# Attention with routed experts and a gated MLP: mask add and row maximum as one VectorE instruction per head

## The chip, the cores and the metric

One core of a Trainium2 chip runs the whole kernel. The metric is the device time of one execution in microseconds, the median of several runs. TensorE is called PE in the profile, VectorE DVE, ScalarE ACT, GpSimd POOL and SyncE, which issues most transfers, SP.

## The reference, cut to what matters

Three layers follow each other, on 2 x 768 = 1536 tokens: attention of 8 heads of 64, a layer in which each token goes to one of 8 experts, and a gated MLP. The change touches the attention alone. Each query sees the keys less than 16 positions away and, beside them, one summary key (the maximum over 32 keys) for each of the 24 blocks of its sequence:

```python
k_sum = k.reshape(B, H, nb, block, D).max(axis=3)          # block 32
v_sum = v.reshape(B, H, nb, block, D).mean(axis=3)
mask_l = np.abs(pos[:, None] - pos[None, :]) < window       # window 16
scores_s = scale * np.einsum('bhsd,bhnd->bhsn', q, k_sum) + np.log(block)
scores_l_m = np.where(mask_l, scale * (q @ k.T), -1000000000.0)
scores_all = np.concatenate([scores_l_m, scores_s], axis=-1)
scores_all = scores_all - np.max(scores_all, axis=-1, keepdims=True)
a = np.exp(scores_all)
a = a / (np.sum(a, axis=-1, keepdims=True) + 1e-09)
return np.matmul(a, np.concatenate([v, v_sum], axis=2))
```

## The kernel before

**Tiles and groups.** The tokens are cut into 12 tiles of 128, six of each batch. A tile of queries needs 160 neighbouring keys (its own 128 and 16 on either side) and 24 summary keys: 184 scores in a row. Two heads make a group; a tile has four groups, so there are 48 (`g`), and `gs` is the group's number in its tile, from which its buffers follow. `bias` holds, for each of the 12 tiles, a mask of 128 x 184: zero inside the band, -1e9 outside it and where the sequence ends, log 32 at the summaries. GpSimd makes it at the start, as one of its constants; `consts_made` tells VectorE that they are there.

**A group's way over the engines.** TensorE forms the scores of both heads in one bank (`scores`, L846; the two banks alternate). VectorE adds the bias into `probs` (L1180), waits for its own add, and reduces to the negated maximum of each row (L1183). ScalarE takes the exponential of each head in place, with the negated maximum as its bias, and sums the row beside it (`exps`, L583). TensorE turns the probabilities, 368 columns padded to 384, in three blocks (`turn_probs`, L854). VectorE copies them out of the bank into `p_t` (`pt_copy`, L1188), and TensorE multiplies them with the values (`outputs`, L863 to L866).

**Order of the work.** Every engine has its instructions in a fixed order, written out by hand, and semaphores hold them together. A step `c` of tile `n` (c from 1 to 4, group g = 4n + c) has on TensorE: the turn of group g + 1, the scores of group g + 3, the outputs of group g. Beside them stand, at c = 1, the turn of the finished tile before (`turn_attended`, L875), and at c = 3 its gate logits (L881) and the turn of the queries two tiles on (L808). VectorE has in the same step the copy of group g + 1 and the bias and maximum of group g + 3; at the end of a tile it divides by the row sums (`x_copy`, L1193, L1195, L1201) and writes `x_tile`, which SyncE stores. ScalarE has the exponentials of group g + 3, at c = 2 the copy `x_t` of the turned tile, at c = 4 the logits and the copy of the turned queries into `q_t`, which also scales them.

**The first tiles hold more.** Tiles 0 to 3 also prepare the keys of the second batch: `turn_k_half` on TensorE, `kt_copy` on ScalarE (L554), the maxima over 32 keys on VectorE (`sum_keys`, L1158), and the spreading of the neighbours and summaries on GpSimd. Before tile 0 and between tiles 2 and 3 TensorE forms the mean values of one batch (`sum_v`, L815 to L827), some 9 us each.

**Loops.** Tiles 0 to 3, 10 and 11 are written out. Tiles 4 to 9 are a hardware loop of three rounds with two tiles each, on TensorE, ScalarE and VectorE; there the tile's number is a register, as is the value that VectorE waits for in `x_copy` at the even tile (`stored`).

**Behind the attention.** VectorE works out the routing (L1235 to L1296), GpSimd gathers the tokens of each expert's block, SyncE loads the weights of the first expert, and TensorE runs 13 blocks and then the MLP.

Of the kernel before, what the change touches and what calls it, by code (L numbers as in the profile page):

```python
# [5 lines left out]
ALU = mybir.AluOpType  # L6
ACT = mybir.ActivationFunctionType
AX = mybir.AxisListType
F32 = mybir.dt.float32
# [5 lines left out]
P = 128  # L15
WINDOW = 16
SPAN = 32
LOG_SPAN = 3.4657359027997265
MASKED = -1.0e9
EPS = 1.0e-9  # L20


def attention_moe_gated_mlp(nc, q, k, v, w_gate, w_out_gate, w1, w2, w2_gate, w2_val, w2_out, out):
    B, H, S, D = q.shape
# [4 lines left out]
    NT = N_TOK // P  # L29
    TB = S // P  # L30
# [3 lines left out]
    LOC = P + 2 * WINDOW  # L34
    NKEY = LOC + NSUM


    HK = 3 * P // 2
# [11 lines left out]
    SCALE = float(D) ** -0.5  # L50
# [9 lines left out]
    with ctx:  # L60
        def sb(name, shape, dt=F32, scope=ctx):
            return scope.enter_context(nc.sbuf_tensor(name, shape, dt))

        def sem(name):
            return ctx.enter_context(nc.semaphore(name))


        bank = [ctx.enter_context(nc.psum_tensor(f"bank{i}", [P, 512], F32)) for i in range(8)]
# [37 lines left out]
        base = sb("base", [P, E], F32)  # L106
# [17 lines left out]
        att = ExitStack()  # L124
# [7 lines left out]

        mean_w = [sb(f"mean_w{i}", [P, 2 * NSUM + 4], F32, att) for i in range(3)]
        mean_end = sb("mean_end", [32, NSUM], F32, att)
        bias = sb("bias", [P, NT, NKEY], F32, att)
        q_in = [sb(f"q_in{i}", [P, DM], F32, att) for i in range(2)]
        q_t = [sb(f"q_t{i}", [P, H, P], F32, att) for i in range(2)]
        probs_p = [sb(f"probs{i}", [P, 2 * HK], F32, att) for i in range(4)]
        probs = [t[:, :].rearrange("p (h j) -> p h j", h=2)[:, :, 0:NKEY] for t in probs_p]
        neg_max = [sb(f"neg_max{i}", [P, 2], F32, att) for i in range(4)]  # L140
# [59 lines left out]
        q_turned = sem("q_turned")  # L200
        qt_ready = sem("qt_ready")
        qk_done = sem("qk_done")
        bias_added = sem("bias_added")
        max_done = sem("max_done")
        exp_done = sem("exp_done")
        p_turned = sem("p_turned")
# [222 lines left out]
        def _(pool):  # L429
            count = [0]  # L430

            def step(ins):
                count[0] += 1
                ins.then_inc(pool_step, 1)
                pool.wait_ge(pool_step, count[0])
# [3 lines left out]
                               pattern=[[-1, P]], channel_multiplier=1).then_inc(ident_made, 1)  # L439
            for ins in (pool.memset(ones[:, :], 1.0), pool.memset(before[:, :], 1.0), pool.memset(upto[:, :, :], 1.0),  # L440
                        *(pool.memset(m[:, :], 1.0 / SPAN) for m in mean_w), pool.memset(mean_end[:, :], 0.0),
                        pool.memset(bias[:, :, 0:LOC], 0.0), pool.memset(bias[:, :, LOC:NKEY], LOG_SPAN)):
                count[0] += 1
                ins.then_inc(pool_step, 1)
            pool.wait_ge(pool_step, count[0])

            for m, offset in zip(mean_w, (-WINDOW, KM - WINDOW - P, KM - WINDOW)):
                step(pool.affine_select(out=m[:, :], in_=m[:, :], compare_op=ALU.is_ge, fill=0.0, base=20 * SPAN + offset,
                                        pattern=[[-SPAN, 2 * NSUM + 4]], channel_multiplier=1))
                step(pool.affine_select(out=m[:, :], in_=m[:, :], compare_op=ALU.is_ge, fill=0.0,  # L450
                                        base=SPAN - 1 - offset - 20 * SPAN, pattern=[[SPAN, 2 * NSUM + 4]],
                                        channel_multiplier=-1))
            step(pool.memset(mean_end[0:WINDOW, NSUM - 1:NSUM], 1.0 / SPAN))

            local = bias[:, :, 0:LOC]
            step(pool.affine_select(out=local, in_=local, compare_op=ALU.is_ge, fill=MASKED, base=-1,
                                    pattern=[[0, NT], [1, LOC]], channel_multiplier=-1))
            step(pool.affine_select(out=local, in_=local, compare_op=ALU.is_ge, fill=MASKED, base=2 * WINDOW - 1,
                                    pattern=[[0, NT], [-1, LOC]], channel_multiplier=1))

            for b in range(B):
                step(pool.memset(bias[:, b * TB, 0:WINDOW], MASKED))
                step(pool.memset(bias[:, b * TB + TB - 1, LOC - WINDOW:LOC], MASKED))
            step(pool.affine_select(out=before[:, :], in_=before[:, :], compare_op=ALU.is_gt, fill=0.0, base=0,
                                    pattern=[[1, P]], channel_multiplier=-1))
            step(pool.affine_select(out=upto[:, :, :], in_=upto[:, :, :], compare_op=ALU.is_ge, fill=0.0, base=0,
                                    pattern=[[1, E], [-1, E]], channel_multiplier=0))
# [76 lines left out]
        def _(act):  # L544
# [25 lines left out]
            def qt_copy(n, i):  # L570

                act.wait_ge(q_turned, n + 1)
                for half in range(2):
                    rows = slice(64 * half, 64 * half + 64)
                    copy(q_t[i][rows, :, :].rearrange("p (a two) c -> p a two c", two=2)[:, :, half, :],
                         bank[3][rows, :].rearrange("p (a c) -> p a c", c=P), scale=SCALE).then_inc(qt_ready, 1)

            def exps(g, gs, n_par):

                act.wait_ge(max_done, g + 1)  # L580
                for hh in range(2):
                    head = 2 * (gs % 4) + hh
                    act.activation(probs[gs % 4][:, hh, :], probs[gs % 4][:, hh, :], ACT.Exp,  # L583
                                         bias=neg_max[gs % 4][:, hh:hh + 1],
                                         accum_out=row_sum[n_par][:, head:head + 1]).then_inc(exp_done, 1)

# [14 lines left out]
            for g in range(3):  # L601
                exps(g, g, 0)
# [179 lines left out]
        def _(pe):  # L782
# [108 lines left out]
            for g in range(3):  # L891

                pe.wait_ge(kall_ready, 3 * (g + 1))
                if g == 2:

                    pe.wait_ge(bias_added, 1)
                scores(0, g, 0)
            turn_probs(0, 0)
            turn_probs(1, 1)
# [227 lines left out]
        def _(dve):  # L1127
            count = [0]

            def step(*both):  # L1130

                for ins in both:
                    count[0] += 1
                    ins.then_inc(dve_step, 1)
                dve.wait_ge(dve_step, count[0])
# [38 lines left out]
                dve.tensor_tensor(w_lo[i][2][:, :], stage[i][2][:, :], w_hi[i][2][:, :].bitcast(F32),  # L1174
                                  ALU.subtract).then_inc(o_lo, 1)

            def bias_max(g, gs, n):

                dve.wait_ge(qk_done, g + 1)
                dve.tensor_tensor(probs[gs % 4][:, :, :], bank[gs % 2][:, 0:2 * HK].rearrange("p (h j) -> p h j", h=2)[:, :, 0:NKEY],  # L1180
                                  bias[:, bass.ds(n, 1), :].to_broadcast([P, 2, NKEY]), ALU.add).then_inc(bias_added, 1)
                dve.wait_ge(bias_added, g + 1)
                dve.tensor_reduce(neg_max[gs % 4][:, :], probs[gs % 4][:, :, :], AX.X, ALU.max, negate=True)\  # L1183
                    .then_inc(max_done, 1)

            def pt_copy(g, gs):
                dve.wait_ge(p_turned, g + 1)
# [24 lines left out]
            def tile(n, u, stored, last=0, units={}):  # L1212
                for c in range(1, 5):
                    if last != 2 or c < 3:
                        pt_copy(4 * n + c + 1, c + 1)
                    if last != 2:
                        bias_max(4 * n + c + 3, c + 3, n + (c + 3) // 4)
                    if c in units and units[c] % 2:
                        sum_keys(HP + units[c] // 2)
                x_copy(n, u, stored)  # L1220
# [2 lines left out]
            tile(1, 1, None, units=K_UNITS[1])  # L1223
            tile(2, 0, 16, units=K_UNITS[2])
            tile(3, 1, 16, units=K_UNITS[3])
            with dve.Fori(2, NT // 2 - 1) as j:
                for u in range(2):
                    tile(2 * j + u, u, 16 * j)
            tile(NT - 2, 0, 8 * (NT - 2), last=1)
            tile(NT - 1, 1, 8 * (NT - 2), last=2)  # L1230

# [232 lines left out]
```

## Time and profile before

| | |
|---|---|
| median of 3 runs | 676.35 us (676.35 to 676.73) |
| profiled execution, span | 672.4 us |
| median less that span | 3.95 us |
| TensorE busy | 610.8 us, 91% of the span |
| VectorE, ScalarE, GpSimd busy | 317.4, 257.5, 52.8 us |
| granted TensorE clock, mean | 0.969 of full speed |

The span runs from the first to the last instruction of one profiled execution; the time of a run also holds what lies around it, and the profiled execution's own time is the span and that part, for which the table has the difference to the median. Busy time is the sum over an engine's instructions. Several engines are busy at once, so the sums say nothing of the order; for that the chain that ended last and the instructions in order of time are read. A matmul's length is modelled and overlaps the next one; the distance between two starts is what the engine really took.

### The profile page before, as it was taken

The page shows a single profiled execution, that of the slowest core. Times are in us where ns is not written, and L with a number is a line of the kernel's source. Part 1 is how long each engine was busy: PE and PEld are TensorE (multiplying, and loading weights), DVE is VectorE, ACT ScalarE, POOL GpSimd, SP SyncE. Part 2 cuts the span into 40 slices and gives each one's busy share as a digit, 9 for nine tenths or more (in the row PEclk, how much of TensorE's full clock was granted, in tenths as well). Part 3 has the DMA queues.
Part 4 walks back from the last instruction along what each step waited for, and adds up shares of the span by engine and source line. Part 5 has one row for each costly group of instructions (what it writes and reads, how often), then busy time and mean ns, then how long its engine had stood idle before and what let it go on. Part 6 is the DMA issues. An engine that isn't in the chain of part 4 may idle for free.

```text
span 672.4 us, 9866 instructions
## 1 busy us (share of the span) xinstructions
PE 610.8 (91%) x3104; PEld 500.4 (74%) x3105; DVE 317.4 (47%) x583; ACT 257.5 (38%) x559; POOL 52.8 (8%) x107
## 2 busy tenths in 40 slices
PE   3888989993579999999958999999999999999997
PEld 3387589983458888888846888888888888888885
DVE  6367388775643543273213534343534343433332
ACT  5376265562332442352203334333333333333331
POOL 7121200000201112111110000000000000000000
PEclk9999999996689999999996999999999999999999
DMA  7763122111681351111108333333533333533301
GB/s 184 166 156 116 32 64 59 50 44 41 223 301 50 127 199 62 36 42 41 47 27 261 95 94 95 94 94 95 156 94 95 94 95 94 157 94 94 95 16 62
DMA packets 90696, 67.86 MB, mean 101 GB/s; under 512 B 32112, under 2 KB 75120, under 8 KB 90672
## 3 DMA queue, kind: packets, MB, share of 16 engines
q1 hardware_dynamic: 86704, 57.32, 29.5%
q0 software_dynamic: 2240, 7.08, 3.1%
q10 hardware_dynamic: 1728, 3.15, 1.3%
q8 instruction: 14, 0.23, 0.2%
q14 instruction: 10, 0.08, 0.0%
HBM read 58.10 MB, written 9.70 MB: 101 GB/s over the span
## 4 chain that ended last, share of the span: by engine, by line
PE 79%; DVE 7%; ACT 5%; DMA 5%; issue 3%; DVEq 1%; SPq 0%; POOLq 0%
PE bank L1076 10%; PE bank L1077 10%; PE bank L1078 10%; PE bank L1089 5%; PE bank L1087 5%; PE bank L1088 5%; PE bank L1026 4%; PE bank L1028 4%; PE bank L1027 4%; PE bank L1007 3%; PE bank L1006 3%; PE bank L1005 3%; PE bank L846 2%; ACT probs L583 2%; DVE probs L1180 2%
## 5 line engine op out<-in xcount | busy, mean ns | idle before, releaser
L1393 DVE TENSOR_TENSOR hid<-bank,sig 128x512 f32<-128x512 f32 x36 | 24.9, 691 | 144.2 <-PE bank L1078 144.2
L1076 PE MATMUL bank<-x_hi,w_hi_g 128*128 128x512 f32 x144 | 58.2, 404 | 0.9 <-DVE x_lo L1386 0.9
L1078 PE MATMUL bank<-x_hi,w_lo_g 128*128 128x512 f32 x144 | 57.8, 402 | 0.0
L583 ACT ACTIVATE probs<-probs,neg_max 128x184 f32<-128x184 f32 x96 | 42.1, 439 | 40.5 <-DVE neg_max L1183 40.2
L1077 PE MATMUL bank<-x_lo,w_hi_g 128*128 128x512 f32 x144 | 57.7, 400 | 0.0
L1089 PE MATMUL bank<-w_hi_o,hid_lo 128*128 128x512 f32 x144 | 57.0, 396 | 0.0
L1087 PE MATMUL bank<-w_hi_o,hid_hi 128*128 128x512 f32 x144 | 57.0, 396 | 0.0
L1077 PE MATMUL bank<-x_lo,w_hi_v 128*128 128x512 f32 x144 | 57.0, 396 | 0.0
L1088 PE MATMUL bank<-w_lo_o,hid_hi 128*128 128x512 f32 x144 | 56.9, 395 | 0.0
L1078 PE MATMUL bank<-x_hi,w_lo_v 128*128 128x512 f32 x144 | 56.8, 395 | 0.0
L1076 PE MATMUL bank<-x_hi,w_hi_v 128*128 128x512 f32 x144 | 56.7, 394 | 0.0
L546 ACT ACTIVATE w_hi_g<-stage_g 128x512 fp32r<-128x512 f32 x36 | 22.8, 632 | 74.0 <-PE bank L1078 74.0
L720 ACT ACTIVATE sig<-bank 128x512 f32<-128x512 f32 x36 | 21.5, 598 | 74.7 <-PE bank L1078 74.7
L1026 PE MATMUL bank<-w_hi,h_hi 128*128 x104 | 42.6, 409 | 2.0 <-DVE h_lo L1314 1.7
L1005 PE MATMUL bank<-w_hi,xe_hi 128*128 128x512 f32 x104 | 42.5, 409 | 1.8 <-DVE xe_lo L1307 1.8
L846 PE MATMUL bank<-k_all,q_t 128*128 128x184 f32 (+1 forms) x192 | 38.2, 322 | 3.9 <-ACT q_t L546 2.6
L1188 DVE COPY p_t<-bank 128x384 f32<-128x384 f32 x48 | 26.5, 552 | 31.6 <-PE bank L854 31.5
L1028 PE MATMUL bank<-w_hi,h_lo 128*128 x104 | 41.3, 397 | 0.0
L1027 PE MATMUL bank<-w_lo,h_hi 128*128 x104 | 41.2, 396 | 0.0
L1007 PE MATMUL bank<-w_hi,xe_lo 128*128 128x512 f32 x104 | 41.1, 396 | 0.0
L1006 PE MATMUL bank<-w_lo,xe_hi 128*128 128x512 f32 x104 | 41.1, 395 | 0.0
L546 ACT ACTIVATE w_hi_o<-stage_o 128x512 fp32r<-128x512 f32 x36 | 22.7, 631 | 39.9 <-PE bank L1089 39.9
(192 smaller groups left out, 1200.7 us busy)
## 6 DMA issues: line engine op xcount, KB each, us to landing
stage_g<-in_moe_w_gate_dram SPq DMA_DIRECT2D x36, 256.0 KB, 3.4
stage_v<-in_moe_w_val_dram SPq DMA_DIRECT2D x36, 256.0 KB, 3.7
stage_o<-in_moe_w_out_dram SPq DMA_DIRECT2D x36, 256.0 KB, 2.7
w_raw<-in_moe_w_dram SPq DMA_DIRECT2D x6, 1024.0 KB, 5.4
w_raw<-in_moe_w_dram SPq DMA_DIRECT2D x3, 2048.0 KB, 9.5
q_in<-in_q_dram SPq DMA_DIRECT2D x12, 256.0 KB, 3.2
k_raw<-in_k_dram SPq DMA_DIRECT2D x6, 512.0 KB, 6.2
x_tokens<-x_tile SPq DMA_DIRECT2D x12, 256.0 KB, 2.2
```

Source lines behind the costliest of these rows:

```text
L1005: pe.matmul(bank[half][:, :], xe_hi[:, kk, :], hi, start=(kk == 0), stop=False)
L1006: pe.matmul(bank[half][:, :], xe_hi[:, kk, :], lo, start=False, stop=False)
L1007: last = pe.matmul(bank[half][:, :], xe_lo[:, kk, :], hi, start=False, stop=(kk == KD - 1))
L1026: pe.matmul(bank[5][:, :], h_hi[:, kk, :], hi, start=(kk == 0), stop=False)
L1027: pe.matmul(bank[5][:, :], h_hi[:, kk, :], lo, start=False, stop=False)
L1028: last = pe.matmul(bank[5][:, :], h_lo[:, kk, :], hi, start=False, stop=(kk == KF - 1))
L1076: pe.matmul(bank[w][:, :], w_hi[u][w][:, cols], x2_hi[:, tg, kk, :], start=(kk == 0), stop=False)
L1077: pe.matmul(bank[w][:, :], w_hi[u][w][:, cols], x2_lo[:, tg, kk, :], start=False, stop=False)
L1078: last = pe.matmul(bank[w][:, :], w_lo[u][w][:, cols], x2_hi[:, tg, kk, :], start=False, stop=(kk == KD - 1))
L1087: pe.matmul(bank[2 + t][:, :], hid_hi[u][:, rows], w_hi[u][2][:, :], start=start, stop=False)
L1088: pe.matmul(bank[2 + t][:, :], hid_hi[u][:, rows], w_lo[u][2][:, :], start=False, stop=False)
L1089: last = pe.matmul(bank[2 + t][:, :], hid_lo[u][:, rows], w_hi[u][2][:, :], start=False, stop=stop)
```

## The change

The add and the reduction of a group (368 elements each) become two instructions, one for each head, of 184 elements. Each adds the mask to the scores, writes the sum to `probs` and the minimum over the row to `neg_max`. So that the minimum is the negated maximum, the scores are negated: the copy of the queries scales by `-SCALE`, the mask's signs are turned, and the exponential gets `scale=-1.0`. The minimum starts from 3.0e38. `bias` has three masks (first tile of a sequence, middle, last) instead of one for each tile, and its `kind` is chosen when the program is written; for that the loop over tiles 4 to 9 on VectorE is written out. The loops of TensorE and ScalarE stay. The semaphore between add and reduction is gone, and TensorE's third score product waits for the first maximum where it waited for the first add.

```diff
+FAR = 3.0e38
...
-        bias = sb("bias", [P, NT, NKEY], F32, att)
+        bias = sb("bias", [P, 3, NKEY], F32, att)
...
-                        pool.memset(bias[:, :, 0:LOC], 0.0), pool.memset(bias[:, :, LOC:NKEY], LOG_SPAN)):
+                        pool.memset(bias[:, :, 0:LOC], 0.0), pool.memset(bias[:, :, LOC:NKEY], -LOG_SPAN)):
...
-            step(pool.affine_select(out=local, in_=local, compare_op=ALU.is_ge, fill=MASKED, base=-1,
-                                    pattern=[[0, NT], [1, LOC]], channel_multiplier=-1))
+            step(pool.affine_select(out=local, in_=local, compare_op=ALU.is_ge, fill=-MASKED, base=-1,
+                                    pattern=[[0, 3], [1, LOC]], channel_multiplier=-1))
...
-            for b in range(B):
-                step(pool.memset(bias[:, b * TB, 0:WINDOW], MASKED))
-                step(pool.memset(bias[:, b * TB + TB - 1, LOC - WINDOW:LOC], MASKED))
+            step(pool.memset(bias[:, 0, 0:WINDOW], -MASKED))
+            step(pool.memset(bias[:, 2, LOC - WINDOW:LOC], -MASKED))
...
-                         bank[3][rows, :].rearrange("p (a c) -> p a c", c=P), scale=SCALE).then_inc(qt_ready, 1)
+                         bank[3][rows, :].rearrange("p (a c) -> p a c", c=P), scale=-SCALE).then_inc(qt_ready, 1)
...
-                    act.activation(probs[gs % 4][:, hh, :], probs[gs % 4][:, hh, :], ACT.Exp,
+                    act.activation(probs[gs % 4][:, hh, :], probs[gs % 4][:, hh, :], ACT.Exp, scale=-1.0,
...
-                    pe.wait_ge(bias_added, 1)
+                    pe.wait_ge(max_done, 1)
...
-            def bias_max(g, gs, n):
-
+            def bias_max(g, gs, t):
                 dve.wait_ge(qk_done, g + 1)
-                dve.tensor_tensor(probs[gs % 4][:, :, :], bank[gs % 2][:, 0:2 * HK].rearrange("p (h j) -> p h j", h=2)[:, :, 0:NKEY],
-                                  bias[:, bass.ds(n, 1), :].to_broadcast([P, 2, NKEY]), ALU.add).then_inc(bias_added, 1)
-                dve.wait_ge(bias_added, g + 1)
-                dve.tensor_reduce(neg_max[gs % 4][:, :], probs[gs % 4][:, :, :], AX.X, ALU.max, negate=True)\
-                    .then_inc(max_done, 1)
+                kind = 0 if t == 0 else 2 if t == TB - 1 else 1
+                for hh in range(2):
+                    ins = dve.tensor_tensor_reduce(probs[gs % 4][:, hh, :], bank[gs % 2][:, hh * HK:hh * HK + NKEY],
+                                                   bias[:, kind, :], 1.0, FAR, ALU.add, ALU.min,
+                                                   neg_max[gs % 4][:, hh:hh + 1])
+                ins.then_inc(max_done, 1)
...
-                        bias_max(4 * n + c + 3, c + 3, n + (c + 3) // 4)
+                        bias_max(4 * n + c + 3, c + 3, (n + (c + 3) // 4) % TB)
...
-            with dve.Fori(2, NT // 2 - 1) as j:
-                for u in range(2):
-                    tile(2 * j + u, u, 16 * j)
+            for n in range(4, NT - 2):
+                tile(n, n % 2, 8 * (n - n % 2))
```

## Rows read from the trace of the kernel before

**Rows 1.** The page: the span, the engines' busy time, the chain that ended last.
```profile
span 672.4 us, 9866 instructions
...
PE 610.8 (91%) x3104; PEld 500.4 (74%) x3105; DVE 317.4 (47%) x583; ACT 257.5 (38%) x559; POOL 52.8 (8%) x107
...
PE 79%; DVE 7%; ACT 5%; DMA 5%; issue 3%; DVEq 1%; SPq 0%; POOLq 0%
```

**Rows 2.** Busy time by engine, then clock, DMA share, GB/s: steady attention, routing.
```profile
120.00:140.00 20.00, 19.14 (x157) 18.65 (x157) 15.37 (x33) 13.03 (x47) 0.00 (x0) 1.00 0.20 52
160.00:165.00 5.00, 0.00 (x0) 0.00 (x0) 4.55 (x26) 0.00 (x0) 0.00 (x0) 0.50 0.00 2
```

**Rows 3.** VectorE in order of time, tiles 5 to 7: start us, length us, instruction.
```profile
112.67 0.54 DVE L1180 TENSOR_TENSOR probs<-bank,bias 128x368 f32<-128x368 f32 x1
113.25 0.54 DVE L1183 TENSOR_REDUCE neg_max<-probs 128x2 f32<-128x368 f32 x1
...
113.89 0.20 DVE L1195 RECIPROCAL row_inv<-row_eps 128x8 f32<-128x8 f32 x1
114.29 0.69 DVE L1201 TENSOR_TENSOR x_tile<-bank,row_inv 128x512 f32<-128x512 f32 x1 [0.20 <-DVE row_inv L1195]
...
115.36 0.53 DVE L1180 TENSOR_TENSOR probs<-bank,bias 128x368 f32<-128x368 f32 x1
...
122.86 0.20 DVE L1195 RECIPROCAL row_inv<-row_eps 128x8 f32<-128x8 f32 x1
123.10 0.69 DVE L1201 TENSOR_TENSOR x_tile<-bank,row_inv 128x512 f32<-128x512 f32 x1
```

**Rows 4.** ScalarE in order of time, the same stretch.
```profile
116.50 0.45 ACT L583 ACTIVATE probs<-probs,neg_max 128x184 f32<-128x184 f32 x1 [1.71 <-DVE neg_max L1183]
116.85 0.19 ACT L583 ACTIVATION_READ_ACCUMULATOR probs<-probs,neg_max 128x1 f32 x1
```

**Rows 5.** TensorE in order of time, the same stretch.
```profile
112.86 0.39 PE L866 MATMUL bank<-v_last,p_t 120*128 x2
113.08 0.50 PE L854 MATMUL bank<-ident,probs 128*128 128x128 f32 x3
...
114.44 0.39 PE L866 MATMUL bank<-v_last,p_t 120*128 x2
115.13 0.63 PE L875 MATMUL bank<-ident,x_tile 128*128 128x128 f32 x4 [0.30 <-DVE x_tile L1201]
...
116.94 0.39 PE L866 MATMUL bank<-v_last,p_t 120*128 x2
117.53 0.55 PE L854 MATMUL bank<-ident,probs 128*128 128x128 f32 x3 [0.20 <-ACT probs L583]
```

**Rows 6.** Waits of TensorE, 84 to 152 us: us in total, times, longest.
```profile
PE bank L854 <- ACT probs L583: 1.9, 7, 0.6
PE bank L875 <- DVE x_tile L1201: 1.7, 4, 0.8
```

**Rows 7.** The chain that ended last, tiles 0 to 4: start us, us, what.
```profile
20.47 0.98 ACT probs L583 x4
...
52.14 0.97 ACT probs L583 x4
...
85.18 0.97 ACT probs L583 x4
```

**Rows 8.** GpSimd in order of time, its last constant.
```profile
12.45 0.14 POOL L476 IOTA iota_me<- 128x8 f32 x1
```

**Rows 9.** VectorE in order of time, routing: short instructions.
```profile
162.07 0.32 DVE L1259 TENSOR_TENSOR le_blk<-le_blk,used 1x168 f32<-1x168 f32 x1
...
163.25 0.17 DVE L1264 TENSOR_SCALAR slot_i<-slot_i 128x12 int32<-128x12 int32 x1
163.34 0.17 DVE L1265 TENSOR_SCALAR slot_i<-slot_i 128x12 int32<-128x12 int32 x1
```

**Rows 10.** The chain that ended last, behind the attention.
```profile
179.23 8.22 DMA w_raw<-in_moe_w_dram
```

More of the change, by code:

```diff
@@ L202, in attention_moe_gated_mlp @@
         qk_done = sem("qk_done")
-        bias_added = sem("bias_added")
         max_done = sem("max_done")
@@ L455, in _ @@
             local = bias[:, :, 0:LOC]
-            step(pool.affine_select(out=local, in_=local, compare_op=ALU.is_ge, fill=MASKED, base=-1,
-                                    pattern=[[0, NT], [1, LOC]], channel_multiplier=-1))
-            step(pool.affine_select(out=local, in_=local, compare_op=ALU.is_ge, fill=MASKED, base=2 * WINDOW - 1,
-                                    pattern=[[0, NT], [-1, LOC]], channel_multiplier=1))
-            for b in range(B):
-                step(pool.memset(bias[:, b * TB, 0:WINDOW], MASKED))
-                step(pool.memset(bias[:, b * TB + TB - 1, LOC - WINDOW:LOC], MASKED))
+            step(pool.affine_select(out=local, in_=local, compare_op=ALU.is_ge, fill=-MASKED, base=-1,
+                                    pattern=[[0, 3], [1, LOC]], channel_multiplier=-1))
+            step(pool.affine_select(out=local, in_=local, compare_op=ALU.is_ge, fill=-MASKED, base=2 * WINDOW - 1,
+                                    pattern=[[0, 3], [-1, LOC]], channel_multiplier=1))
+            step(pool.memset(bias[:, 0, 0:WINDOW], -MASKED))
+            step(pool.memset(bias[:, 2, LOC - WINDOW:LOC], -MASKED))
             step(pool.affine_select(out=before[:, :], in_=before[:, :], compare_op=ALU.is_gt, fill=0.0, base=0,
```

## The prediction

> **What bounds the kernel now.** I read the page first. TensorE is busy 91% of the span, VectorE 47%, and 79% of the chain that ended last lies on TensorE [rows 1]. So a cheaper VectorE instruction is worth nothing where TensorE is fed. The changed lines run in the attention, from 18 to 152 us, and there the reader has to look at the few places where TensorE waits. In the steady part TensorE is busy 19.14 of 20 us at the full clock, 2.4 GHz [rows 2]; what is left is small, but VectorE stands behind almost all of it.
>
> The stretch in order of time shows how. Take one tile, four head pairs, 112 to 121 us. The scores of the last pair end, VectorE adds the bias at 112.67 and reduces at 113.25, and goes on to the row sums and to x_tile, which starts at 114.29 and lasts 0.69 [rows 3]. TensorE needs x_tile for the turn at 115.13. Its block before that, the last of the outputs, started at 114.44; where nothing waits the next block starts 0.22 behind it (112.86, 113.08). So TensorE stood 0.69 - 0.22 = 0.47 us [rows 5]. Next on VectorE: add at 115.36 [rows 3], exp at 116.50 [rows 4], the turn of the probabilities on TensorE at 117.53 behind a block of 116.94: 0.59 - 0.22 = 0.37 us lost [rows 5]. Both stalls hang on one chain, scores, add, maximum, x_tile, add, maximum, exp. The next tile loses less at its first stall, 0.31 (the same reading one tile later): there x_tile starts 0.24 behind the reciprocal's start, here 0.40 behind it [rows 3]. That 0.16 is the wait on x_stored with the loop's register as its value, on even tiles only. A pair of tiles loses 0.47 + 0.37 + 0.31 + 0.37 = 1.52 us, and there are three such pairs. The waits list has the same places, seven on exp and four on x_tile, with less time, since the modelled ends of matmuls cover part of each gap [rows 6].
>
> In tiles 0 to 4 the chain that ended last leaves TensorE and goes over VectorE and ScalarE again and again; its exps at 20.47, 52.14 and 85.18 are three of nine places of this kind [rows 7].
>
> **What the change removes and adds.** Before, a group has one add over 368 elements and one reduction over 368, 0.54 us each; the reduction waits for the add. The pair occupies VectorE 0.58 + 0.46 = 1.04 us (the next instruction starts about 0.08 before the end of the one before it, as 163.25 and 163.34 show with 0.17 each [rows 9]). From the start of the add to the start of exp it is 116.50 - 115.36 = 1.14 us [rows 3, 4].
>
> After, a group has two fused instructions of 184 elements. None is in this trace, so I bound it. A two-input instruction takes 0.32 us for 168 elements [rows 9] and 0.54 for 368 [rows 3], about 0.34 for 184. *Cheapest:* each head costs just that, 0.26 until the next may start, a pair 0.52, and 0.26 + 0.34 + 0.03 = 0.63 to the start of exp. *Dearest:* a head costs as much as an add and a reduction of its own with the wait between, 0.38 + 0.26 = 0.64, a pair 1.28. *Between:* ScalarE's exp with a sum beside it shows a second row, the read of the accumulator, 0.19 us long and 0.35 behind the start [rows 4]. If VectorE does the like, with its short instruction of 0.17 that the next follows in 0.09 [rows 9], a head takes 0.26 + 0.09 = 0.35, a pair 0.70, and exp starts 0.35 + 0.26 + 0.17 + 0.03 = 0.81 us behind the first. I take this, as ScalarE's row is the nearest to an instruction that also reduces. So each group frees VectorE 1.04 - 0.70 = 0.34 us sooner and lets exp start 1.14 - 0.81 = 0.33 us sooner.
>
> The Trainium skill has a rule of the same kind (VectorE: DVE Perf Modes, Two Vector instructions with no wait between them): an op that also writes its accumulator counts as two instructions. No row of this case shows it for VectorE; without the read the sum would be that of the cheapest case.
>
> **The sum, place by place.** *Start:* group 1's exp begins at 20.47. It will follow group 0's, which can start at 18.32 (VectorE is then free of the key maxima) + 0.81 and holds ScalarE 0.88: 20.0. That is 0.44 us, and the value sums on TensorE start that much sooner. TensorE's third score product now waits for the first maximum, not for the first add: 0.24 later, but still ahead of VectorE's need for it. *Tiles 0 to 4:* eight times the chain passes from one group's scores over its maximum to exp, and behind it a copy of keys or queries or the next turn: once in tile 0, twice in tile 1 (through a key maximum to exp at 52.14 [rows 7]), three times in tile 2, twice in tile 3 up to exp at 85.18. Eight times 0.33 is 2.64. Read like the stalls above, TensorE's own work leaves 0.87, 0.65 and 0.80 for the double places, so 0.66 is cut in none by more than 0.01. *Tiles 4 to 10:* the chain of an odd tile gains 0.34 + 0.33 = 0.67 against stalls of 0.68; that of an even tile 0.16 more, since the unrolled code waits on a constant: 0.83 against 0.84. Three pairs give 4.5. *End:* at 150.09 the turn waits longer for x_tile (0.8 us is the longest wait [rows 6]); it gains 0.34, and nothing is gained behind it. Together 0.44 + 2.64 + 4.5 + 0.34 = 7.9 us.
>
> *Costed at nothing:* the smaller bias. GpSimd's constants end at 12.6 us [rows 8] and VectorE comes to the first score at 18.32, held by the key maxima; they would have to be 5.7 us later to matter. The signs in the copy of q and in exp alter no count and no size. The unrolled loop adds straight code on VectorE; tiles 0 to 3 are straight code already and the trace shows no stall for instructions there. *What is late next:* TensorE itself. Gate logits, query copy and p_t copy all have 0.5 us or more of room in the steady tile.
>
> *Does it reach the end?* Behind the attention the chain is routing on VectorE, the gathers, the load of 2 MB of weights, 8.22 us [rows 10], then TensorE. All of it is issued only once routing is done, so the whole tail moves. The result: the profiled span of 672.4 less 7.9 is 664.5. The median of the runs is 3.95 above that span, so 676.35 - 7.9 = 668.45, say 668.5.
>
> **Rivals.** *The accumulator is dearer (0.17).* If each head holds VectorE 0.43 and exp starts 0.97 behind the first, both gains are halved to about 0.18: start 0.25, eight places 1.4, steady tiles 6 x 0.35 + 3 x 0.16 = 2.6, end 0.2, in all 4.4 us: 672. For it: an unknown instruction; against it: nothing in the rows asks for 0.08 more.
>
> *The fusion saves no time (0.10).* The instruction takes both inputs and the running minimum at half the rate: 184 elements cost what 368 do, 0.54, a pair occupies 0.46 + 0.09 + 0.46 + 0.09 = 1.10. Or the cost goes by instructions, and there are two before and two after. Either way the chain keeps its length and only the loop's constant wait gives up to 3 x 0.16: 676. Against it: 0.32 for 168 elements and 0.54 for 368 say that time goes by elements [rows 3, 9]. Two rules of the Trainium skill stand on this side. VectorE: DVE Perf Modes (Rules for kernel authors) says not to fuse for speed and to lower the number of operations instead; by it the count of two stays and the gain is nil. The Vector Engine (DVE) Microarchitecture Reference (Points that are easy to get wrong) says that a scalar-tensor-tensor form with two SBUF sources that are not bf16 runs at half rate; here one source is in PSUM, so it asks for nothing here if it holds by the letter.
>
> *Slower (0.07).* A head holds VectorE longer than 0.52 us, half of today's 1.04: from there each place above turns into a loss. At the dearest, 0.64 a head, a pair occupies 1.28 and exp starts about 0.27 later than today: start 0.5, eight places 2.2, steady 6 x 0.51 - 0.5 = 2.6, end 0.2: 5.5 us slower, 682. For it: the unknown again; against it: one instruction would have to cost as much as the two that it replaces.
>
> *The gain is made and given back (0.04).* TensorE idles through routing and is granted 0.50, the level of 1.2 GHz, there [rows 2]; where the higher one returns could cost a few matmuls, some 1 to 3 us, in the stretch that then waits for weights anyway: 670 to 671.
>
> **How the numbers follow.** The forecast case has 0.62. Its own range runs from TensorE fully fed (cheapest: 0.6 at the start, eight places cut by TensorE's work to 3.3, steady 4.56, end 0.5, in all 9.0: 667.3) to a head at 0.40 (670.5). With the dearer accumulator and the case given back the range ends at 675; the two cases left out above hold 0.17, and 0.4 is added below the floor for some twenty gaps read to 0.02 each. 0.2% is 1.35 us, about what a measurement of this kernel can tell from no change. Faster by more: 0.62 + 0.17 + 0.04 = 0.83, less 0.02 for an overlap of the last two: 0.81. Within: 0.10 and 0.01 of the slower case, 0.11. Slower: 0.08.
>
> **What would show it.** In the changed profile: the fused instruction near 0.34 us, 96 of them, with a short row of the same line behind each if the accumulator is read; the first fused instruction to exp 0.8 us instead of 1.14; x_tile at most 0.25 behind the reciprocal on every tile; a pair of steady tiles in 16.3 us instead of 17.8; the waits of TensorE on exp and x_tile nearly gone between 84 and 148 us; the value sums of the second batch 2.9 us or so sooner; routing starting 7.9 us sooner and the rest of the trace only shifted. What would make it wrong: a fused instruction of 0.45 us or more, a new stall of VectorE for instructions in the unrolled tiles, or a clock that comes back later behind routing.

## The result, and the profile after

The changed kernel takes 664.53 us (median of 4 runs, 662.98 to 665.39), the kernel before beside it 676.35 (674.84 to 676.73): the ratio is 0.9836, 95% interval 0.9815 to 0.9857. It is faster, as forecast, but by 11.8 us where 7.9 were forecast, and 664.53 lies outside the range of 666.9 to 675.0.

The page of the changed kernel, the lines that answer to [rows 1]: span, busy time, the engines' shares of the chain that ended last.

```profile
span 662.7 us, 9896 instructions
...
PE 607.6 (92%) x3104; PEld 499.4 (75%) x3105; DVE 298.0 (45%) x679; ACT 258.8 (39%) x559; POOL 48.8 (7%) x105
...
PE 85%; DMA 5%; ACT 4%; DVE 4%; issue 2%; SPq 0%; DVEq 0%; POOLq 0%
```
The span is 9.7 us shorter. TensorE's share of the chain rises from 79 to 85%, VectorE's falls from 7 to 4. VectorE has 96 more instructions and is busy 19.4 us less.

VectorE in order of time, a tile end in the middle of the attention, as in [rows 3]: start us, length us, instruction.

```profile
106.86 0.35 DVE L1180 CUSTOM_DVE_ANT_0 probs<-bank,bias 128x184 f32<-128x184 f32 x1
107.13 0.08 DVE L1180 DVE_READ_ACCUMULATOR2_ANT neg_max<- 128x1 f32 x1
107.13 0.35 DVE L1180 CUSTOM_DVE_ANT_0 probs<-bank,bias 128x184 f32<-128x184 f32 x1
107.40 0.08 DVE L1180 DVE_READ_ACCUMULATOR2_ANT neg_max<- 128x1 f32 x1
107.40 0.17 DVE L1192 TENSOR_SCALAR row_eps<-row_sum 128x8 f32<-128x8 f32 x1
107.61 0.20 DVE L1194 RECIPROCAL row_inv<-row_eps 128x8 f32<-128x8 f32 x1
107.84 0.69 DVE L1200 TENSOR_TENSOR x_tile<-bank,row_inv 128x512 f32<-128x512 f32 x1
...
108.92 0.34 DVE L1180 CUSTOM_DVE_ANT_0 probs<-bank,bias 128x184 f32<-128x184 f32 x1
...
115.67 0.20 DVE L1194 RECIPROCAL row_inv<-row_eps 128x8 f32<-128x8 f32 x1
115.91 0.69 DVE L1200 TENSOR_TENSOR x_tile<-bank,row_inv 128x512 f32<-128x512 f32 x1
```
The fused instruction is one row of 0.35 us, and the read of the accumulator a second one of 0.08. The second head's instruction starts with the first one's read, at 107.13: the read holds nothing up. A pair occupies VectorE for 107.40 - 106.86 = 0.54 us, where it was 1.04 before, and x_tile starts 0.23 (107.84) and 0.24 (115.91) behind the reciprocal, on even and odd tiles alike.

ScalarE, the exponential of the pair that begins at 108.92, as in [rows 4].

```profile
109.57 0.45 ACT L582 ACTIVATE probs<-probs,neg_max 128x184 f32<-128x184 f32 x1 [1.07 <-DVE neg_max L1180]
```
From the first fused instruction to exp it is 109.57 - 108.92 = 0.65 us, where it was 1.14.

TensorE in the same stretch, as in [rows 5].

```profile
107.05 0.39 PE L865 MATMUL bank<-v_last,p_t 120*128 x2
107.27 0.50 PE L853 MATMUL bank<-ident,probs 128*128 128x128 f32 x3
107.61 0.79 PE L845 MATMUL bank<-k_all,q_t 128*128 x4
...
108.62 0.39 PE L865 MATMUL bank<-v_last,p_t 120*128 x2
108.85 0.61 PE L874 MATMUL bank<-ident,x_tile 128*128 128x128 f32 x4
...
110.64 0.39 PE L865 MATMUL bank<-v_last,p_t 120*128 x2
110.86 0.50 PE L853 MATMUL bank<-ident,probs 128*128 128x128 f32 x3
```
The turn of x_tile starts 0.23 behind the last block of the outputs (108.62, 108.85), the next turn of probabilities 0.22 (110.64, 110.86): both stalls are gone. TensorE's waits from 84 to 148 us, as in [rows 6]: total us, times, longest.

```profile
PE bank L880 <- ACT x_t L545: 0.7, 1, 0.7
PE bank L874 <- DVE x_tile L1200: 0.3, 1, 0.3
PE bank L874 <- ACT logits L545: 0.3, 1, 0.3
```
Nothing there waits for exp any more, and x_tile is waited for once, at the last tile. A pair of steady tiles takes 16.13 us (turns of x_tile at 100.78, 108.85, 116.91 us), where it took 17.78.

The chain that ended last, the places of [rows 7] and [rows 10] and the start of the routing: start us, us, what.

```profile
19.02 1.84 ACT probs L582 x8
...
50.11 0.97 ACT probs L582 x4
...
81.01 0.97 ACT probs L582 x4
...
147.10 0.27 DVE r_max L1233
...
169.65 8.56 DMA w_raw<-in_moe_w_dram
```
Routing starts at 147.10, where it started at 156.36, and the load of the weights at 169.65 instead of 179.23: behind the attention everything is only earlier, by 9.3 to 9.7 us. The parts of this gain, each from the starts of the same work in the two traces: start 0.60 (forecast 0.44); tile 0, 0.49 (0.33); tile 1, 0.95 (0.66); tile 2, 1.16 (0.99); tile 3, 0.96 (0.66); the six steady tiles, between the gate logits of tiles 4 and 10, 4.95 (4.5); last tile 0.47 (0.34). That is 9.58.

### The profile page after: what moved, and what is told of

Same layout as the page of the kernel before. It is cut to its first block, busy times and chain, and to the rows that moved or that the text cites. A ratio compares the mean times of both kernels' runs of the same rounds, so it can differ in the third digit from the quotient of the medians.

```text
span 662.7 us, 9896 instructions
## 1 busy us (share of the span) xinstructions
PE 607.6 (92%) x3104; PEld 499.4 (75%) x3105; DVE 298.0 (45%) x679; ACT 258.8 (39%) x559; POOL 48.8 (7%) x105
## 4 chain that ended last, share of the span: by engine, by line
PE 85%; DMA 5%; ACT 4%; DVE 4%; issue 2%; SPq 0%; DVEq 0%; POOLq 0%
PE bank L1076 10%; PE bank L1075 10%; PE bank L1077 10%; PE bank L1088 5%; PE bank L1086 5%; PE bank L1087 5%; PE bank L1025 4%; PE bank L845 4%; PE bank L1027 4%; PE bank L1026 4%; PE bank L1006 3%; PE bank L1004 3%; PE bank L1005 3%; PE bank L853 2%; PE bank L1013 2%; ACT probs L582 2%
## 5 line engine op out<-in xcount | busy, mean ns | idle before, releaser
L582 ACT ACTIVATE probs<-probs,neg_max 128x184 f32<-128x184 f32 x96 | 42.2, 439 | 28.4 <-DVE neg_max L1180 28.1
```

## The experiments

The kernel before ran beside the experiments too, 63 times in three groups: medians 675.29, 675.55 and 675.96 us, single times from 673.37 to 680.01. A ratio is always to the kernel before in the same group, with its 95% interval; it is estimated from all their executions and differs by up to 0.003 from the quotient of the two medians. Two lengths are read in every trace: *first scores to routing*, from TensorE's first score product to VectorE's first routing instruction, and *first to last value sum*, from the first to the last product of `v_first` in the value sums (L815 before, L814 after), which spans tiles 0 to 2.

**The changed kernel once more.** No edit.

> The changed kernel as it is, timed again beside the kernel before. Theory A (the base was read wrongly: the profiled execution of before was some 2 us faster than its median, and the rest of the median over the span is about 1.8 us as in the changed kernel): spans differ by 9 to 10 us between kernels, time less span is 1.8 us for both, executions of one kernel scatter by 1 to 2 us, and the gain over many rounds is 9 to 11.5 us. Theory B (the change also takes 2 us from what lies around the span): time less span is 3.9 us for the kernel before and 1.8 for the changed one.

It took 665.81 us (663.55 to 666.36) against 675.29, ratio 0.9833 (0.9801 to 0.9864). The profiled execution took 666.36 with a span of 664.5: 1.86 around the span. The first trace of the changed kernel has 664.47 and 662.7: 1.77. Theory A holds on this side; the other side is the next experiment. The two medians are 9.5 us apart here and were 11.8 in the first comparison. Over all executions on record the kernel before has a median of 675.6 us (63) and the changed one 665.1 (10), 10.5 apart, so 11.8 is rather high. From first scores to routing this trace takes 131.3 us, the first one 130.8; the attention is nearly the same, and the clock falls somewhat earlier at its end (0.97 in the stretch 140 to 145 us). The rest of the 1.8 us between the two spans lies behind the start of routing, 517.3 us here and 515.6 there.

**The kernel before once more**, for a second trace with its own time.

> The kernel before as it is, for a second trace and its own time beside its span. Theory A (what lies around the span is 1.8 us for every kernel; the profiled execution of the forecast was a fast one): time less span 1.8 us, ratio 1.00, and where this span is longer than 672.4, rows show TensorE's granted clock below full at some place where the first trace had it full. Theory B (it is 3.9 us for the kernel before): time less span 3.9.

Ratio 0.9991 (0.9971 to 1.0011). The profiled execution took 678.95 us with a span of 677.2: 1.75 around the span, not theory B's 3.9. In the 63 executions of the kernel before it is 1.71 to 1.93. So the trace of the forecast, with its span of 672.4, was an execution of about 674.2 us, 2.2 below the median that the forecast subtracted from. And this second trace shows what lifts other executions. Busy time of each engine in stretches of 2 us, then the granted clock, as in [rows 2].

```profile
42.00:44.00 2.00, 0.65 (x4) 0.31 (x3) 1.90 (x6) 1.95 (x3) 0.00 (x0) 1.00 0.93 211
44.00:46.00 2.00, 1.90 (x9) 1.90 (x9) 0.70 (x3) 1.02 (x5) 0.00 (x0) 0.62 0.62 140
46.00:48.00 2.00, 2.00 (x12) 2.00 (x12) 0.52 (x1) 0.97 (x4) 0.00 (x0) 0.53 0.63 142
66.00:68.00 2.00, 0.21 (x3) 0.06 (x2) 0.43 (x2) 1.48 (x5) 0.05 (x1) 1.00 0.00 0
68.00:70.00 2.00, 2.00 (x6) 0.81 (x7) 1.85 (x4) 0.00 (x0) 0.71 (x3) 0.59 0.00 0
70.00:72.00 2.00, 2.00 (x6) 0.74 (x5) 0.00 (x0) 0.00 (x0) 0.00 (x0) 0.56 0.52 153
```
TensorE is busy 0.65 of 2 us while it waits for the keys' copies and the queries' copy at the start of tile 1, and the clock then falls to 0.50, 1.2 GHz, for part of the next 4 us. The same behind the wait for the last key copy ahead of the value sums. In the first trace the same waits stand (0.69 and 0.26 of 2 us busy at 42 to 44 and 64 to 66), and the clock stayed at 1.00. From first to last value sum it is 49.1 us here and 45.8 there: these two falls cost 3.3 us. Of the 4.8 us between the two spans another 1.2 lie behind the start of routing (517.2 and 516.0 us), so the falls are not the whole scatter.

**Spare work in these waits, kernel before.** First in the three waits at the start (17.7 to 21.5 us), since another trace had the clock low there:

```diff
+            def fill(count):
+                for _ in range(count):
+                    pe.transpose(bank[2][:, 0:P], ident[:, :], ident[:, :])
...
                 if g == 2:
+                    fill(10)
                     pe.wait_ge(bias_added, 1)
                 scores(0, g, 0)
+            fill(5)
             turn_probs(0, 0)
+            fill(4)
             turn_probs(1, 1)
```

> Kernel before with 19 spare turns of the identity in TensorE's three waits between 17.7 and 21.5 us, none of them read. If executions of the kernel before scatter upward because the clock sometimes falls in these waits, the scatter shrinks (before: 673.9 to 679.5) and the median comes 1 to 2 us nearer to 674; trace with clock 1.00 from 18 to 26 us. If not: same median, same scatter. If the spare work delays the third score product: up to 0.5 us slower.

676.58 us (674.27 to 678.80), ratio 1.0011 (0.999 to 1.0032). The clock was 1.00 at the start, and the scatter stayed: the trace has both falls of the second trace again, at 44 and at 68 us. So the start isn't where most of the scatter comes from. Then in the waits where two traces had it:

```diff
+            def fill(count, to):
+                for _ in range(count):
+                    pe.transpose(bank[to][:, 0:P], ident[:, :], ident[:, :])
...
                         if c == 1:
-
+                            if place == 1:
+                                fill(7, 7)
                             pe.wait_ge(qt_ready, 2 * n + 4)
...
+            fill(9, 7)
             pe.wait_ge(k_parted, TB)
...
+            pe.wait_ge(qt_ready, 10)
+            fill(15, 3)
             pe.wait_ge(kt_copied, 2 * HP + K_UNITS[2][4] + 1)
```

> Kernel before with 31 spare turns of the identity in TensorE's waits at the end of tile 0, in the first step of tile 1 and ahead of the second value sums; none of them is read. In the second trace of the kernel before the clock fell to 0.50 behind the waits at 42 to 44 and at 66 to 68 us, in the first trace it did not. If the scatter of the kernel before comes from these falls, it shrinks: no time above 676.5, median 674 to 674.8, against 675.3 to 676.4 without. If the falls come from something else, scatter and median stay (673.4 to 679.6). If the spare work delays the chain, up to 1 us slower.

674.81 us (672.80 to 676.61, 12 runs) against 675.96 (673.79 to 680.01, 17 runs), ratio 0.998 (0.9959 to 1.0001). Six of the 17 runs beside it were above 676.61, none of the 12 was; the expected bounds, 676.5 and a median of 674.8, were missed by 0.1 and 0.01. The same stretches in its trace:

```profile
42.00:44.00 2.00, 2.00 (x18) 1.82 (x17) 1.39 (x4) 1.93 (x6) 0.00 (x0) 1.00 0.81 180
44.00:46.00 2.00, 2.00 (x20) 2.00 (x19) 1.08 (x2) 0.87 (x5) 0.00 (x0) 1.00 0.58 130
64.00:66.00 2.00, 1.84 (x16) 1.46 (x15) 0.42 (x2) 1.49 (x5) 0.35 (x2) 1.00 0.04 8
66.00:68.00 2.00, 2.00 (x11) 0.93 (x9) 1.54 (x4) 0.00 (x0) 0.41 (x2) 1.00 0.00 0
```
TensorE is busy through the waits and the clock stays. The spread shrinks from 6.2 to 3.8 us and the median by 1.15; the interval of the ratio still touches 1, so the size of it is not settled. The changed kernel has the first of these waits in a shorter form. TensorE ahead of the turn in the last step of tile 0, kernel before, then the changed one:

```profile
41.47 0.39 PE L866 MATMUL bank<-v_last,p_t 120*128 120x64 f32 x2
42.63 0.55 PE L854 MATMUL bank<-ident,probs 128*128 128x128 f32 x3 [0.77 <-ACT k_in L546]
```
```profile
40.64 0.39 PE L865 MATMUL bank<-v_last,p_t 120*128 120x64 f32 x2
41.54 0.55 PE L853 MATMUL bank<-ident,probs 128*128 128x128 f32 x3 [0.52 <-ACT k_in L545]
```
From one start to the next it is 1.16 us before and 0.90 after. The wait on the queries' copy behind it stays (0.68 and 0.69 us), and the one ahead of the second value sums goes from 1.79 to 1.30 us. In the 2 us up to the scores TensorE is busy 0.55 before and 0.80 after. The waits are shorter, then, but not gone. None of four traces with the fused instructions throughout and no spare work shows a fall below 1.00 between 16 and 90 us; of five of the kernel before and of it with the loop written out or spare work, three do.

A trace is one execution, but the mean granted clock is on record for each. Of the 63 executions of the kernel before, 14 have 0.962 or less and take 678.11 us or more; the other 49 have at least 0.964 and take at most 677.43. The same low clock was in 11 of 46 executions of the experiments that leave the waits of tiles 0 to 3 as long as before or put them back (loop written out 2, no edit 1, spare work at the start 3, both lengths put back 5), and in 1 of 46 of those that shorten or fill them (none of the 12 with spare work here; the one is of the experiment with VectorE's occupation put back). So the low clock goes with the length of these waits, whether the instructions are fused or not. The mean doesn't tell where the clock was low in an execution.

**VectorE's loop alone.** The kernel before, with nothing but the loop over tiles 4 to 9 written out.

```diff
-            with dve.Fori(2, NT // 2 - 1) as j:
-                for u in range(2):
-                    tile(2 * j + u, u, 16 * j)
+            for n in range(4, NT - 2):
+                tile(n, n % 2, 8 * (n - n % 2))
```

> Kernel before with nothing but VectorE's loop over tiles 4 to 9 written out; add and maximum stay apart. If the loop costs only the wait on a register's value at the even tiles, 3 x 0.16 = 0.5 us come back, and x_tile starts 0.24 behind the reciprocal on every tile. If writing out the loop is a large part of the gain, 2 us or more. If straight code stalls VectorE, it is slower than before.

676.18 us, ratio 1.0002 (0.9979 to 1.0024). VectorE at the ends of two neighbouring tiles:

```profile
106.17 0.20 DVE L1195 RECIPROCAL row_inv<-row_eps 128x8 f32<-128x8 f32 x1
106.41 0.69 DVE L1201 TENSOR_TENSOR x_tile<-bank,row_inv 128x512 f32<-128x512 f32 x1
...
114.98 0.20 DVE L1195 RECIPROCAL row_inv<-row_eps 128x8 f32<-128x8 f32 x1
115.22 0.69 DVE L1201 TENSOR_TENSOR x_tile<-bank,row_inv 128x512 f32<-128x512 f32 x1
```
x_tile starts 0.24 behind the reciprocal on both. From the last value sum to the last scores the trace takes 78.5 us, the kernel before 79.0: the forecast 0.5, too little for the time to show. In this execution the clock was granted 0.81 from 20 to 22 us, 0.50 from 22 to 24 and 0.84 from 24 to 26: the value sums start 7.2 us behind the first scores instead of 6.3, and the last one starts 46.6 us behind the first instead of 45.8, some 1.7 us together.

**Only VectorE's occupation put back.** A fill of 600 elements behind the pair, after its signal.

```diff
...
                 ins.then_inc(max_done, 1)
+                dve.memset(spare[g % 4][:, :], 0.0)
```

> Changed kernel with a fill of 600 elements behind each pair of fused instructions, after the signal: VectorE is held about 1.04 us a group as before, but exp starts as early as in the changed kernel. If both parts count as in the forecast's sum, the steady tiles lose their first stall again (0.47 us each, 2.8 in all) and the last tile 0.5: 3 to 3.5 us slower than the changed kernel, and the first tiles as in it. If only the time to exp matters: no change against the changed kernel. If only VectorE's occupation matters: as slow as before, 9 to 10 us.

668.40 us against the changed kernel's 665.81 in the same group; ratio to before 0.988 (0.9847 to 0.9913). First scores to routing: 134.5 us against 130.8 and 131.3 in the two traces of the changed kernel, 3.2 to 3.7 more. TensorE's waits from 84 to 148 us:

```profile
PE bank L875 <- DVE x_tile L1202: 2.3, 7, 0.9
PE bank L846 <- ACT q_t L546: 0.6, 1, 0.6
PE bank L875 <- ACT logits L546: 0.3, 1, 0.3
```
The first stall is back, seven times on x_tile, the second one on exp is not. This is what the sum says: one length sets one stall. The steady tiles have 2.5 us of it (2.8 expected), the last tile most of the rest, and tiles 0 to 3 hardly any: from first to last value sum it is 43.4 us (changed kernel 43.2). In the medians it is only 2.6 us more, less than the 3 to 3.5 expected. The fill holds VectorE somewhat longer than meant, 1.18 us a pair instead of 1.04, as the next experiment's rows show; so it puts back the length and a little more.

**Both lengths put back.** The same fill ahead of the signal, which it now gives.

```diff
...
-                ins.then_inc(max_done, 1)
+                dve.memset(spare[g % 4][:, :], 0.0).then_inc(max_done, 1)
```

> Changed kernel with the fill of 600 elements ahead of the signal: both VectorE's occupation of about 1.04 us a group and the 1.14 us to exp are as in the kernel before, with the fused instructions, three masks and written-out loop kept. If the gain is all from these two lengths, it is gone but for the loop's 0.5 us: 674 to 676, ratio 0.997 to 1.001 to the kernel before. If fusing gives something else (fewer semaphores, the smaller mask, one port less): 2 us or more remain.

678.65 us, ratio 1.0036 (1.0011 to 1.0062): slower than the kernel before, where 0.997 to 1.001 was expected. VectorE at a tile's end tells why (the rows between are the second head and its read):

```profile
114.42 0.35 DVE L1181 CUSTOM_DVE_ANT_0 probs<-bank,bias 128x184 f32<-128x184 f32 x1
...
114.97 0.08 DVE L1181 DVE_READ_ACCUMULATOR2_ANT neg_max<- 128x1 f32 x1
115.12 0.56 DVE L1184 MEMSET spare<- 128x600 f32 x1
115.60 0.11 DVE L1193 TENSOR_SCALAR row_eps<-row_sum 128x8 f32<-128x8 f32 x1
```
The fill starts 0.15 behind the last read and is 0.56 long: a pair holds VectorE 115.60 - 114.42 = 1.18 us, not 1.04, and exp starts at 115.72, 1.30 behind the first instruction, not 1.14. The fill was 0.15 us longer than meant. With it the forecast's own sum gives 0.3 at the start, eight times 0.16, six times 0.30 less 0.5, and 0.14 at the end: 3.0 us slower. From first scores to routing it was 142.7 against 140.1, 2.6 slower. So nothing of the gain is left once the two lengths are back, and for fewer semaphores and the smaller mask the two sums leave 0.4 us at most.

**Twelve masks, sign turned.** `bias` has its old size, indexed by the tile's number.

```diff
-        bias = sb("bias", [P, 3, NKEY], F32, att)
+        bias = sb("bias", [P, NT, NKEY], F32, att)
...
-                                                   bias[:, kind, :], 1.0, FAR, ALU.add, ALU.min,
+                                                   bias[:, n, :], 1.0, FAR, ALU.add, ALU.min,
```

> Changed kernel with the mask for each of the 12 tiles kept, sign turned. GpSimd's constants end some 4 us later, at 12.6, still ahead of VectorE's first use at 18.3: no change against the changed kernel, ratio 0.983. If the mask's size counts: 0.5 us or more slower.

664.23 us (662.51 to 665.55), ratio 0.9837 (0.981 to 0.9864), the same as the changed kernel. Its last constant starts at 12.44 us, in the changed kernel at 8.21, and nothing waits for either.

**Fused only up to group 19.** From group 20 on the sum and the minimum are two instructions again, on negated scores.

```diff
...
+                if g >= 20:
+                    dve.tensor_tensor(probs[gs % 4][:, :, :], bank[gs % 2][:, 0:2 * HK].rearrange("p (h j) -> p h j", h=2)[:, :, 0:NKEY],
+                                      bias[:, kind:kind + 1, :].to_broadcast([P, 2, NKEY]), ALU.add).then_inc(bias_added, 1)
+                    dve.wait_ge(bias_added, g - 19)
+                    dve.tensor_reduce(neg_max[gs % 4][:, :], probs[gs % 4][:, :, :], AX.X, ALU.min).then_inc(max_done, 1)
+                    return
```

> Changed kernel with the fused instructions only for groups 0 to 19, which covers the start and the chain up to tile 4; from group 20 on add and minimum are two instructions over 368 elements again, on negated scores. If the gain adds up place by place as the two traces say, the value sums of the second batch are as early as in the changed kernel (43.2 us behind the first ones), the steady tiles take 8.8 us each, and the gain in the span is 4.2 + 0.5 to 5 us: ratio 0.992 to 0.994. If the steady tiles gave all, ratio 1.00.

669.32 us, ratio 0.9888 (0.9857 to 0.9919), the span 667.9: 4.5 less than in the first trace of before, where the places add up to 4.7 (0.60 at the start, 3.56 in tiles 0 to 3, 0.5 for the loop). From first to last value sum it is 43.2 us, and from there to the last scores 77.6 us, the changed kernel 73.1, the kernel before 79.0. In time it is 6.6 us below the median beside it, 2 more than the span says, and the ratio is lower than the 0.992 to 0.994 expected: the same excess as in the first comparison, with the fused start and first tiles alone. This too fits the falls of the clock in tiles 0 to 3, and the base that was read too high.

**A signal for each head.** The first exponential needn't wait for the second head.

```diff
-                act.wait_ge(max_done, g + 1)
                 for hh in range(2):
+                    act.wait_ge(max_done, 2 * g + hh + 1)
...
-                ins.then_inc(max_done, 1)
+                    ins.then_inc(max_done, 1)
```

> Changed kernel with one signal for each head, so that the first exponential starts after the first fused instruction. Where the chain over exp sets the end (the start, tiles 0 to 3) each place gains up to 0.27 us, but most are already limited by TensorE: 0.5 to 1.2 us faster than the changed kernel in the span, the same in the steady tiles (8.07 us a tile). The rival, that exp does not lie on the path any more: no change. If the signals of two instructions cost VectorE time, slower.

662.48 us (661.20 to 664.21), ratio 0.9799 (0.9768 to 0.983), against 665.81 for the changed kernel in the same group: the fastest version. VectorE, then ScalarE:

```profile
106.02 0.34 DVE L1180 CUSTOM_DVE_ANT_0 probs<-bank,bias 128x184 f32<-128x184 f32 x1
106.28 0.08 DVE L1180 DVE_READ_ACCUMULATOR2_ANT neg_max<- 128x1 f32 x1
```
```profile
106.40 0.45 ACT L582 ACTIVATE probs<-probs,neg_max 128x184 f32<-128x184 f32 x1 [1.07 <-DVE neg_max L1180]
```
Exp starts 106.40 - 106.02 = 0.38 behind the first fused instruction, where it was 0.65. The value sums start 5.4 us behind the first scores (changed kernel 5.7), from first to last value sum it is 42.2 (43.2), and from there to the last scores 72.5 (73.1): 1.9 us, where 0.5 to 1.2 was expected. The span is 3.3 us shorter, but 1.0 of that is a first score that began earlier in this execution, and 0.4 lies behind the start of routing; neither is of the edit, and a steady tile takes 8.07 us as before. So the 3.3 us between the medians is more than the edit is worth.

## Why the prediction missed

The chain of waits held as forecast. What missed is the step from the trace to the time, and two sizes, all to one side. Of the 4.0 us between 668.5 and 664.53 they are these.

- **"The median of the runs is 3.95 above that span, so 676.35 - 7.9": 2.2 us, the largest.** The step took all of 3.95 for time around the span. That part is near 1.8 (1.71 to 1.93 in all executions of the kernel before), and the profiled execution took about 674.2, below the median. The 2.2 us are executions slower than the one that was read. Some 0.75 of it is the small sample: the median of three was 676.35, that of 63 is 675.6. A good part of the rest are falls of the clock behind two waits at the start of tile 1 and ahead of the second value sums: two traces show both, spare work in the waits takes away all times above 676.61 and 1.15 us of the median (the interval touches no change), and the low clock is rare where the waits are shorter. That the changed kernel's shorter waits are why it has so few falls is well supported by this, but not shown for each fall. A smaller part is not of the change at all: behind the start of routing two executions of the same kernel differ by 1.2 us before and 1.7 after. The forecast read the clock at one steady stretch and the waits of one execution, and never asked what a wait could cost in another; its range had no term for the base.
- **"I take this, as ScalarE's row is the nearest": 1.1 us.** The read of the accumulator is a row of its own, as bounded, but takes 0.08 us beside the next instruction and nothing of VectorE's time. A pair occupies 0.54, not 0.70, and exp starts 0.65 behind, not 0.81. The cheapest case had 0.52 and 0.63 and gave 9.0 us. The Trainium skill's rule (VectorE: DVE Perf Modes, Two Vector instructions with no wait between them), that such an op counts as two instructions, agrees with the rows 107.13 and 107.40. Both cases were in the range.
- **"TensorE fully fed (cheapest: ... in all 9.0": 0.7 us.** The profiled span lost 9.7, and this case, meant as the floor, said 9.0. TensorE's block behind a wait is itself longer: the turn of the probabilities takes 0.34 to the next block in the changed kernel (107.27, 107.61) and took 0.38 behind a stall before (117.53, 117.91 us); the turn of x_tile takes 0.44 (108.85, 109.29) and took 0.46 (115.13, 115.59). A stall that goes takes 0.02 to 0.04 more along, 0.12 a pair of tiles: three pairs gained 4.95 where the stalls as read allowed 4.56. The double places in tiles 1 and 3 gained 0.95 and 0.96 where 0.87 and 0.80 were allowed.

What held: the chain through scores, maximum, x_tile and exp, and its two stalls (one length put back brings back one stall, both put back take the whole gain); the eight places in the first tiles; 0.5 us for the loop; nothing for the mask; the shift carried to the end undiminished, 9.58 at the last tile and 9.7 in the span. The half-rate rival and the rule not to fuse for speed (the Trainium skill, VectorE: DVE Perf Modes, Rules for kernel authors) fell with the first row of the changed profile: 184 elements take 0.35 us with both operations, 368 took 0.54 with one, and the number of instructions went up by 96 while VectorE's busy time fell by 19.4 us.

## What to carry to other kernels

Ask of a cheaper instruction which stall of the bounding engine hangs on its length and which on its end, and price the two apart; here each had its own stall. Subtract a gain in the trace from the time of the profiled execution, not from the median of a few others, and look for what lifts those above it: here waits of one to two microseconds on TensorE cost its clock afterwards in some executions. And look at what shares a signal: with one for each head, 1.9 us more came off the changed kernel's attention.

## What the runs showed of the hardware

A fused add and minimum over 184 elements, one input in PSUM, takes 0.35 us, where an add alone took 0.32 over 168 and 0.54 over 368; the read of its accumulator takes 0.08 us, in the shadow of the next instruction. The granted clock fell to 0.50 behind waits in which TensorE was busy 0.65 and 0.21 of 2 us, in some executions and not in others with the same waits, and cost 3.3 us for two falls. Behind a wait on a register's value in the loop VectorE's next instruction started 0.16 us later than behind one on a constant (0.40 and 0.24 behind the reciprocal).
